# Attention stage on one core: state product and diagonal on quarters of the TensorE array, the old state added in PSUM

### What is the reference?

```python
# B, H, S, D = 4, 8, 768, 48
for t in range(S):
    kt, vt, rt, wt = k[:, :, t], v[:, :, t], r[:, :, t], w[:, :, t]
    cur = einsum('bhd,bhe->bhde', u[None] * kt, vt)
    y[:, :, t] = einsum('bhd,bhde->bhe', rt, state + cur)
    state = wt[:, :, :, None] * state + einsum('bhd,bhe->bhde', kt, vt)
x = y.transpose(0, 2, 1, 3).reshape(B * S, H * D)
# then x = moe(x); out = relu6-gated feed-forward(x)
```

### What does the change do?

The block-diagonal copies of the state (`state`, and ScalarE's two copies for each unit) are dropped. The product with the old state and the diagonal sums are made for each head on 64 rows by 64 columns of the array (`by_quadrant`: eight matmuls in place of four). VectorE's addition of the old state to the update is replaced by a TensorE matmul with the identity that adds the old state into the update's PSUM bank (`carry`). The two masks are split by pairs of heads in place of even and odd heads, and the value products of the first two pairs wait for the first mask alone. VectorE multiplies the diagonal behind the decay scan that follows `y_T` of the unit before, and TensorE makes its sums right behind the scores. The host orders the heads 0, 2, 4, 6, 1, 3, 5, 7 in the output's columns and in the later weights' rows.

```diff
-            def front(b, c):
+            def decays(b, c):
 ...
                 ready(dve, rest_done, n)
                 nc.vector.reciprocal(linit[:, :, 0:1], rest[q][:, :, 0:1]).then_inc(init_done, 1)
+
+            def front(b, c):
 ...
+            def diagonal(b, c):
+                n, s = b * CH + c, c % SLOTS
+                ready(dve, dp_done, n)
+                free(dve, yT_done, n, 1)
+                nc.vector.tensor_tensor(dvT, DP, vT_raw[s].rearrange("p (x a) t -> p x (a t)", x=2),
+                                        ALU.mult).then_inc(dv_done, 1)
+
             def step(b, c, more):
 ...
-                for i, (at_done, mask_done) in enumerate(((at0_done, mask0_done), (at1_done, mask1_done))):
-                    ready(dve, at_done, n)
-                    nc.vector.tensor_tensor(att[q].rearrange("p (a i) t -> p a i t", i=2)[:, :, i, :],
-                                            AT[i].rearrange("p (a t) -> p a t", a=PAIRS),
-                                            tri[:].rearrange("p (o t) -> p o t", o=1).to_broadcast([P, PAIRS, P]),
+                ready(dve, at_done, n)
+                for x, mask_done in enumerate((mask0_done, mask1_done)):
+                    nc.vector.tensor_tensor(att[q].rearrange("p (a i) t -> p i a t", i=2)[:, :, 2 * x:2 * x + 2, :],
+                                            ATS[:, :, 2 * x * P:2 * x * P + 2 * P].rearrange("p i (a t) -> p i a t", a=2),
+                                            tri[:].rearrange("p (o r t) -> p o r t", o=1, r=1).to_broadcast([P, 2, 2, P]),
                                             ALU.mult).then_inc(mask_done, 1)
-                ready(dve, dp_done, n)
-                free(dve, yT_done, n, 1)
-                nc.vector.tensor_tensor(dvT.rearrange("p a t -> p (a t)"), DP, vT_raw[s].rearrange("p a t -> p (a t)"),
-                                        ALU.mult).then_inc(dv_done, 1)
-                if 0 < c < CH - 1:
-                    ready(dve, u_done, update(b, c))
-                    ready(dve, st_done, update(b, c - 1))
-                    nc.vector.tensor_tensor(stmp, UP, sc[q], ALU.add).then_inc(stmp_done, 1)
 ...
-                nc.vector.tensor_tensor(y_T[q].rearrange("p a t -> p (a t)"), YP, dvT.rearrange("p a t -> p (a t)"),
-                                        ALU.add).then_inc(yT_done, 1)
+                nc.vector.tensor_tensor(y_T[q], YP, dvT, ALU.add).then_inc(yT_done, 1)
                 if more >= 2:
                     if c:
                         ready(dve, st_done, update(b, c - 1))
+                    decays(*after(*after(b, c)))
+                if more >= 1:
+                    diagonal(*after(b, c))
+                if more >= 2:
                     front(*after(*after(b, c)))
 ...
-            nc.vector.tensor_tensor(u_sum, bones.rearrange("p (o m) -> p o m", o=1).to_broadcast([P, PAIRS, P]),
-                                    u_d.rearrange("p (a o) -> p a o", o=1).to_broadcast([P, PAIRS, P]),
-                                    ALU.mult).then_inc(u_sum_done, 1)
+            nc.vector.tensor_copy(u_sum, u_d.rearrange("p (a o) -> p a o", o=1).to_broadcast([P, PAIRS, HP2])).then_inc(u_sum_done, 1)
+            diagonal(0, 0)
 ...
# ScalarE
-                    ready(act, st_done, update(b, c))
-                    free(act, y_done, n, 1)
-                    for h in range(2):
-                        half = slice(HP2 * h, HP2 * h + HP2)
-                        ins = nc.scalar.copy(state[1 - q][half, :, half], sc[1 - q][half])
-                    ins.then_inc(bd_done, 1)
 ...
# TensorE
+            def by_quadrant(dst, weights, moving, last):
+                for j in range(2):
+                    for y in range(2):
+                        for x in range(2):
+                            rows, outs, i = slice(HP2 * x, HP2 * x + HP2), slice(HP2 * y, HP2 * y + HP2), 2 * j + y
+                            ins = pe.matmul(dst[outs, x, j * P:(j + 1) * P], weights[rows, i, :], moving[rows, i, :],
+                                            start=(j == 0), stop=last and j == 1, skip_group_check=True)
+                return ins
 ...
-                for i in range(PAIRS):
-                    ins = pe.matmul(DP[:, i * P:(i + 1) * P], u_sum[:, i, :], rk[c % 3][:, i, :], start=True, stop=True)
-                ins.then_inc(dp_done, 1)
+                free(pe, yT_done, n, 1)
+                pe.sem_inc(pe_turns, 1)
+                by_quadrant(DP, u_sum, rk[c % 3], True).then_inc(dp_done, 1)
+
+            def carry(b, c):
+                if 0 < c < CH - 1:
+                    ready(pe, st_done, update(b, c - 1))
+                    pe.matmul(UP.rearrange("p a b -> p (a b)"), ident[:], sc[c % 2].rearrange("p a b -> p (a b)"),
+                              start=True, stop=False, skip_group_check=True)
 ...
+                ready(pe, dv_done, n)
                 if c:
-                    ready(pe, bd_done, update(b, c - 1))
+                    ready(pe, st_done, update(b, c - 1))
                     ready(pe, rp_done, n)
-                    for i in range(PAIRS):
-                        pe.matmul(YP[:, i * P:(i + 1) * P], state[q][:, i, :], r_raw[s][:, i, :],
-                                  start=(i == 0), stop=False, skip_group_check=True)
+                    pe.sem_inc(pe_turns, 1)
+                    by_quadrant(YP, sc[q], r_raw[s], False)
 ...
-                ready(pe, mask0_done, n)
-                ready(pe, mask1_done, n)
-                for h in range(H):
-                    i, half = h // 2, slice(HP2 * (h % 2), HP2 * (h % 2) + HP2)
-                    ins = pe.matmul(YP[half, i * P:(i + 1) * P], v_sb[s][:, h * HP2:(h + 1) * HP2], att[q][:, h, :],
-                                    start=(c == 0), stop=(h == H - 1), skip_group_check=True)
+                for j, mask_done in enumerate((mask0_done, mask1_done)):
+                    ready(pe, mask_done, n)
+                    for x in range(2):
+                        for y in range(2):
+                            h, outs = 4 * j + 2 * y + x, slice(HP2 * y, HP2 * y + HP2)
+                            ins = pe.matmul(YP[outs, x, j * P:(j + 1) * P], v_sb[s][:, h * HP2:(h + 1) * HP2], att[q][:, h, :],
+                                            start=(c == 0), stop=(j == 1), skip_group_check=True)
                 ins.then_inc(y_done, 1)
                 if more:
                     scores(*after(b, c))
+                    diagonal(*after(b, c))
                     transpose_k(*after(b, c))
 ...
                 if more:
-                    diagonal(*after(b, c))
+                    carry(*after(b, c))
```

More of the change, by code:

```diff
@@ L42 @@
 EW = 2 * D + GW
-FILLED = 9 + 2 + 1 + 4
+FILLED = 6 + 2 + 1 + 4
 SHAPED = FILLED + 3
-CONSTS = SHAPED + 4
+CONSTS = SHAPED + 2
+HEADS = (0, 2, 4, 6, 1, 3, 5, 7)
 LEAD = 6
@@ L136, in build @@
         att = a.ring(2, H, P)
-        state = a.ring(2, PAIRS, P)
         sc = a.ring(2, PAIRS, HP2)
-        stmp = a.take(PAIRS, HP2)
         rk = a.ring(3, PAIRS, P)
-        dvT = a.take(PAIRS, P)
-        y_T = a.ring(2, PAIRS, P)
+        dvT = a.take(2, 2 * P)
+        y_T = a.ring(2, 2, 2 * P)
         y_sb = a.ring(RAW, DM)
-        bones = a.take(P)
         u_d = a.take(PAIRS)
-        u_sum = a.take(PAIRS, P)
+        u_sum = a.take(PAIRS, HP2)
         ew = a.take(PAIRS, EW)
-        AT = [psum[:, 0, :], psum[:, 1, :]]
-        YP = psum[:, 2, :]
+        ATS = psum[:, 0:2, :]
+        YP, DP = psum[:, 2:4, 0:2 * P], psum[:, 2:4, 2 * P:4 * P]
         UP = psum[:, 4, 0:PAIRS * HP2].rearrange("p (a b) -> p a b", a=PAIRS)
         KP = psum[:, 5, :]
-        DP = psum[:, 6, :]
         XP = psum[:, 7, 0:PAIRS * EW].rearrange("p (a e) -> p a e", a=PAIRS)
@@ L250, in build @@
         ktok_done = sem("ktok_done")
-        at0_done = sem("at0_done")
-        at1_done = sem("at1_done")
+        at_done = sem("at_done")
         mask0_done = sem("mask0_done")
@@ L255, in build @@
         u_done = sem("u_done")
-        stmp_done = sem("stmp_done")
         st_done = sem("st_done")
-        bd_done = sem("bd_done")
         dp_done = sem("dp_done")
@@ L286, in build @@
         turns = sem("turns")
+        pe_turns = sem("pe_turns")
         sp_turns = sem("sp_turns")
@@ L417, in _ @@
                 pool.sem_inc(x, LEAD)
-            for t in (last1, ident[:], linit, ew, bones, u_d, state[0], state[1], zrow[:]):
+            for t in (last1, ident[:], linit, ew, u_d, zrow[:]):
                 nc.gpsimd.memset(t, 0.0).then_inc(consts, 1)
@@ L509, in _ @@
         def _(dve):
-            for x in (rest_done, init_done, lead_done, kd_done, mask0_done, mask1_done, stmp_done, dv_done,
+            for x in (rest_done, init_done, lead_done, kd_done, mask0_done, mask1_done, dv_done,
                       yT_done, w1l_done, w2l_done, xgl_done, hl_done, yg_done, wml_done, xlo_done, g6_done,
@@ L516, in _ @@
                 half = slice(HP2 * q, HP2 * q + HP2)
```

(59 more changed lines are left out.)

### What did one profiled run look like?

One profiled execution on the slowest core, in us unless ns is written; L12 is line 12 of the kernel. 1 busy time (PEld: TensorE's weight loads), 2 busy tenths in 40 slices (PEclk: granted clock), 3 DMA queues, 4 the chain that ended last, 5 costly groups with the idle time before them and its releaser, 6 DMA issues.

```text
span 776.4 us, 13482 instructions
## 1 busy us (share of the span) xinstructions
PE 704.6 (91%) x4842; PEld 651.8 (84%) x4842; DVE 429.1 (55%) x625; ACT 298.8 (38%) x546; POOL 115.1 (15%) x144
## 2 busy tenths in 40 slices
PE   2999898962599999984999999999999999999997
PEld 1988787862599999983989899999989999999986
DVE  5899998977476776673654433333343333334332
ACT  0434344421255555552543333333333333334322
POOL 6233444300322223331000000000000000000000
PEclk9999999985699999997999999999999999999999
DMA  8787777114355665643440200110020011001001
GB/s 336 267 290 278 279 276 271 63 62 162 122 198 208 228 234 207 226 149 128 117 127 2 81 0 0 42 39 0 0 81 0 0 37 44 0 0 41 1 1 41
DMA packets 27816, 90.06 MB, mean 116 GB/s; under 512 B 3590, under 2 KB 15914, under 8 KB 22544
## 3 DMA queue, kind: packets, MB, share of 16 engines
q1 hardware_dynamic: 18000, 74.03, 27.0%
q10 hardware_dynamic: 7456, 9.46, 3.4%
q0 software_dynamic: 2336, 6.26, 2.3%
HBM read 73.25 MB, written 17.30 MB: 117 GB/s over the span
## 4 chain that ended last, share of the span: by engine, by line
PE 74%; DVE 5%; DMA 1%; issue 1%; POOL 0%; ACT 0%; POOLq 0%; DVEq 0%; SPq 0%
PE psum L991 23%; PE psum L990 23%; PE psum L989 23%; PE psum L1024 1%; PE psum L985 1%; PE psum L942 1%; DVE attention L549 1%; PE psum L973 1%; DVE attention L531 1%; DMA experts<-xa_dram,from_col 1%; DMA last<-xb_dram 1%; DVE attention L540 0%; PE psum L952 0%; DMA xb_dram<-experts,to_col 0%; DVE logits L606 0%
## 5 line engine op out<-in xcount | busy, mean ns | idle before, releaser
L731 DVE SCALAR_TENSOR_TENSOR last<-last,psum 128x512 f32<-128x512 f32 x96 | 65.9, 687 | 163.0 <-ACT last L857 163.0
L989 PE MATMUL psum<-wm_hi,g_hi 128*128 128x384 f32 x384 | 129.6, 338 | 0.0
L991 PE MATMUL psum<-wm_hi,g_lo 128*128 128x384 f32 x384 | 129.5, 337 | 0.0
L857 ACT ACTIVATE last<-psum,three 128x512 f32<-128x512 f32 x96 | 66.3, 690 | 163.2 <-PE psum L991 163.2
L990 PE MATMUL psum<-wm_lo,g_hi 128*128 128x384 f32 x384 | 128.9, 336 | 0.0
L989 PE MATMUL psum<-xT_hi,wm_hi 128*128 128x512 f32 x288 | 112.3, 390 | 1.6 <-DVE xT_lo L716 1.6
L991 PE MATMUL psum<-xT_hi,wm_lo 128*128 128x512 f32 x288 | 113.7, 395 | 0.0
L990 PE MATMUL psum<-xT_lo,wm_hi 128*128 128x512 f32 x288 | 113.5, 394 | 0.0
L735 DVE TENSOR_TENSOR g_lo<-last,g_hi 128x512 fp32r<-128x512 f32 x96 | 66.5, 693 | 67.3 <-PE psum L991 53.6
L860 ACT CAST g_hi<-last 128x512 fp32r<-128x512 f32 x96 | 59.7, 622 | 74.6 <-DVE last L731 74.6
L989 PEld LDWEIGHTS psum<-wm_hi,g_hi 128*128 128x128 f32 x384 | 72.2, 188 | 3.7
(11 more groups left out here) (135 smaller groups left out, 1131.7 us busy)
## 6 DMA issues: line engine op xcount, KB each, us to landing
experts<-w_in_dram SPq DMA_DIRECT2D x17, 1536.0 KB, 6.7
attention<-wrkv_dram SPq DMA_DIRECT2D x24, 1024.0 KB, 5.5
attention<-wrkv_dram SPq DMA_DIRECT2D x24, 260.0 KB, 2.9
last<-wm_in_dram SPq DMA_DIRECT2D x16, 384.0 KB, 3.2
xa_dram<-attention ACTq DMA_DIRECT2D x24, 192.0 KB, 2.8
xb_dram<-attention ACTq DMA_DIRECT2D x24, 192.0 KB, 3.0
last<-xb_dram SPq DMA_DIRECT2D x6, 768.0 KB, 5.4
out_dram<-last SPq DMA_DIRECT2D x6, 768.0 KB, 3.9
```

The source lines that it names most:

```text
L731: nc.vector.scalar_tensor_tensor(out=g6[i], in0=rel[i], scalar=6.0, in1=FP[i], op0=ALU.min, op1=ALU.mult).then_inc(g6_done, 1)
L857: nc.scalar.activation(rel[i], FP[i], ACT.Relu, bias=three[:, 0:1]).then_inc(rel_done, 1)
L989: pe.matmul(dst, a_hi, b_hi, start=first, stop=False)
L991: return pe.matmul(dst, a_lo, b_hi, start=False, stop=last)
```

### How long did it take before?

| | |
|---|---|
| runs, median (lowest to highest) | 778.5 us (777.31 to 779.78) |
| profiled execution: its own time, and its span | 778.19 us, 776.4 us |
| TensorE busy in the whole span | 704.6 us (91%) |
| VectorE busy in the whole span | 429.1 us (55%) |
| stretch 50 to 75 us (attention): TensorE, VectorE, ScalarE, GpSimd busy | 22.42, 22.80, 9.56, 9.67 us of 25 |
| granted TensorE clock in that stretch | 1.00 |

### Faster or slower?

Change in run time: +0.54%.

The changed kernel takes 782.19 us (median, 781.87 to 784.08) against 778.27 us before: a ratio of 1.0054, with a 95% interval of 1.0037 to 1.0071. It is slower by about 4 us (3.9 by the medians, 4.2 by the ratio). The profiled execution itself took 784.08 us, with a span of 782.0 us (before: 778.19 and 776.4), so it is the longest of the runs, and its difference in span, 5.6 us, is larger than that of the medians.

A forecast was written before the change was run, and what follows sets the result against it. The prediction took a loop through VectorE and TensorE in the attention stage as the bound: +2.9 us over about 22 units and about -1.8 at the two ends sum to +1.1, giving 779.5 us, between 775.5 and 784.5.

The forecast's parts named there:

- no clear change: Whole kernel: time within 0.3% of the kernel before, chance 0.44, against 0.24 for faster and 0.32 for slower.
- a loop through VectorE's chain and the value products: Attention stage: masks, value products and y_T on VectorE and TensorE set the period of 6.24 us per unit.
- The sum of the loop: Attention units: moved dvT adds 0.60 us, earlier value products gain 0.47; some 0.13 longer, +2.9 us over about 22 units.
- The quarters: TensorE in attention: the diagonal's four products take 1.08 us; in quarters an estimated 0.55 to 0.7, the state product likewise.
- strongest way to slower: Attention diagonal: quarters overlap only two at a time, dvT waits, some 0.4 us per unit, about 788 us; slower 0.32.
- The two ends: Start and end of attention: u_sum halves, the first diagonal is shorter, the last unit gains; about -1.8 us together.
- TensorE is thus relieved, but it waits for masks anyway, so this pays nothing in the steady loop: Attention's steady loop: quarters and carrying the state lighten TensorE, but it waits for masks, so no gain there.
- the later stages are unchanged: Stages behind the attention: no change, so no term in the sum.

### Why was the prediction right and where it failed?

The kernel got slower because TensorE worked longer at its lower clock of 1.2 GHz, in two places: behind waits in the attention stage (2.0 us in that of the two profiles whose time, 781.84 us, is nearer the median) and at the entries of the layers behind it (2.1 us there). The first is tested: with those waits filled, 1.4 to 2.6 us of the loss are gone. The second is read from the profiles, and why it differs is open. And the kernel did not get faster because the gain of the split masks was spent on a multiplication that was moved out of a wait: with that one back in the wait the kernel takes 0.9923 of the time before.

The forecast was 779.5 us (775.5 to 784.5), with no clear change as the likeliest outcome. The measured 782.2 us lies in the range, but the kernel is slower by 0.54%, beyond the 0.3%. That it lies in the range is owed to the range's width: the terms that the sum had came to about -0.4 us (+1.8 in the loops, -2.2 at the ends) against +1.1 forecast, and what moved the time is a term that it did not have.

**What sets the time where the change acts.** The forecast said that a loop through VectorE's chain and the value products sets the period, so that a lighter TensorE pays nothing in it. That was right. The diagonal's four products took 1.08 us and take 0.67 on quarters, and the period did not fall: it went from 6.24 to 6.32 us. Cutting VectorE's multiplication of the diagonal to 32 of 256 columns brought it to 5.85 us with TensorE's work unchanged.

**The sum of the loop.** The forecast added 0.60 us for the multiplication, which leaves the wait and enters VectorE's gapless part, and took off 0.47 for the split of the masks, +0.13 per unit. Measured are 0.59 us of pitch and 0.52 us (waiting for both masks again raised the period by that much), +0.08 per unit, or 1.8 us over 22 units. This is where the change's gain went: the split would have shortened the loop, and the move of the multiplication ate all of it. Moved back into the wait, with its sums in a PSUM bank of their own and made by products of 128 rows, the period is 6.12 us and the kernel takes 772.8 us, 0.9923 of the time before.

**Why it was moved.** In the change the sums share two banks with the output, so the output's products wait until VectorE has read them. "PSUM — Partial Sum Buffer" of the Trainium skill (section "PSUM bank collisions raise a hardware error") says that two engines must not touch one bank and quadrant of partitions at a time. No run here shows such a collision.

**The quarters.** The forecast estimated 0.55 to 0.7 us for eight quarter products, and took as its strongest way to slower that they overlap only two at a time (1.08 us, about 788 us). They took 0.67 us, and the multiplication meets its sums in time in regular units. "TensorEngine Tiling (Array Packing)" of the Trainium skill (section "64×64 Mode (4 tiles)") lists the four tiles; the trace agrees that they overlap, and shows 0.67 us where an even fourfold overlap would take, by estimate from that row, half of 1.08.

**The two ends.** The forecast took off 1.8 us there. The first y_T came 1.7 us earlier and the last loop was 0.56 us shorter, together 2.2 us: right in kind, and 0.4 us more than forecast.

**The step that failed** is "TensorE is thus relieved, but it waits for masks anyway, so this pays nothing in the steady loop", together with "the later stages are unchanged". For the steady loop that held. But it took TensorE's longer waits elsewhere, at the batch ends and at the start, as free, so the sum had no term for the clock. In the first profile the clock fell to 1.2 GHz behind two of three batch ends (2.3 us over regular loops of 6.32), and by its products' durations TensorE ran at the lower level in most of the first loop's 8.26 us (1.9 us over a regular one). In a second profile of the same kernel the falls cost 1.4 us at one batch end and 0.6 us in the first loop. With idle TensorE given products of constants at the batch ends and at the start, which computes nothing of use, the first loop took 6.41 us, and all loops from the second to the last but one 6.31 to 6.33 us. The ratio to the kernel before went from 1.0054 to 1.0020, about 2.6 of the 4.2 us; the medians of the changed kernel without and with these products, on different chips, differ by 1.4 us. This is net of 1.0 us that they cost in the last loop, where they stand in no wait.

"The later stages are unchanged" holds for their instructions and not for their time. In six profiles of the changed kernel and of variants of it they need 609.2 to 610.0 us, and in the one profile before 607.8. All of this lies ahead of the first output product of the last layer: from there on all need 406.9 to 407.0 us. The way to it from the layer's first product takes 7.6 to 9.1 us in these six and 6.2 before, and the first product itself 0.77 and 0.47 us, so TensorE enters the layer at its lower clock. In the second profile 1.5 of the 2.1 us lie there and 0.6 earlier, in the experts' layer (granted clock 0.96 from 209.9 to 229.9 us, and 1.00 from 208.6 to 228.6 before the change). The products of constants, which stand in the attention stage, change nothing here (609.8 us).

In the second profile the whole adds up: -1.6 us until the first y_T, -0.6 in the last loop, -0.4 for one loop of 6.63 us that only the kernel before has, +1.8 in 22 loops, +2.0 for the low clock in the attention, +2.1 behind it; together 3.3, and the spans differ by 3.4 us.

**What stays open.** What makes the clock fall at one batch end and not at another is not shown: the same 1.50 us of idle time were followed by a fall in three cases and by none in three, and the kernel in which all value products wait for both masks idled 2.19 us there without any fall. Nor is it shown that the change itself makes the later layers longer. With the multiplication cut, which leaves the later layers' instructions as they are, these took 607.1 us, and the way in the last layer 6.2 us. The kernel before, too, has executions at a lower mean granted clock: beside the second series of the changed kernel, its 12 executions at 0.968 or 0.969 took 777.07 to 778.50 us and its 5 at 0.964 to 0.966 took 778.76 to 781.48, while all 12 of the changed kernel stand at 0.957 to 0.964. No trace shows where the longer ones of the kernel before lose their time, so a part of the loss may be no more than how often each kernel meets the lower clock there.

### What carries over to other kernels?

A wait is a place to hide work in: before an instruction is moved out of one, look at whether its engine has a gap where it goes. Here the moved multiplication cost 0.59 us per unit, more than the 0.52 us that a better split of the masks gave; with a PSUM bank of its own for its input it stayed in the wait, and the kernel became faster than before (772.8 us). And a lighter TensorE is not free when it only waits more: count the granted clock at the longest waits as a term of the sum, with the rows of both levels, and leave room for it in the range.

### What did the runs show of the hardware?

The granted clock fell to 0.50 (1.2 GHz) behind three of six idle stretches of 1.50 us in two profiles of the changed kernel (in the units before, TensorE idled 0.25 us at the same place), and stayed there for 3.4 to 6.8 us. It held through 2.19 us in another kernel, so the length of the idle stretch alone did not decide. At the lower level the scores took 2.08 us and not 1.16. Filling such a stretch with products that nobody reads cost nothing where it stood in a wait (the loops there took 6.31 to 6.33 us, as the regular ones), and 1.0 us in the last loop, where it did not. The same products at the entry of the last layer took 6.2 to 9.1 us from profile to profile, by how long the clock stayed low.

Eight products of 64 rows by 64 columns of the array, with 128 moving columns, took 0.67 us, where four of 128 by 128 took 1.08.
